# Quarter-array fp32 products in attention, paired value tokens and weights loaded in thirds

### What does this kernel compute?

```python
# q, k, v: (2, 8, 768, 64) fp32; block 32, window 16
k_sum = k.reshape(B, H, nb, block, D).max(axis=3)
v_sum = v.reshape(B, H, nb, block, D).mean(axis=3)
scores_l = where(|i - j| < window, scale * q @ k.T, -1e9)
scores_s = scale * q @ k_sum.T + log(block)
a = softmax(concat([scores_l, scores_s]))
x = a @ concat([v, v_sum])                    # reshaped to (1536, 512)
g = x @ w_gate;  y = (silu(g) * (x @ w_val)) @ w_out           # d_ff 1536
h = y @ w_in                                                   # d_ff 2048
P = a0 + a1*h + a2*h**2 + a3*h**3
Q = 1 + |b0|*|h| + |b1|*h**2
out = (P / (Q + 1e-6)) @ w_out2
```

### What was edited?

A query or key half is turned by eight fp32 products of 64 output partitions with the identity as moving operand, instead of four 128-wide transposes, so that each head lands on the partitions of its side. One copy then takes a whole bank: ScalarE copies even tokens, VectorE odd ones. The block diagonal and its zeroes are gone: each head's scores are a product on a 64x64 quarter of the array. GpSimd adds even and odd value tokens of a tile, and one product per tile makes the sums. There are four slots for tiles instead of three, and four banks in the first turns. Idle bf16 products run at the start and among the first turns. Gate and value weights load in three column parts, the later two and the output weights from the end of attention. At the join of the layers the second hidden product of layer two comes before the last output product of layer one, and VectorE and ScalarE take up the first quotients earlier.

```diff
-NAT = 3
+NAT = 4
...
-        q_diag = carve(2 * GT * HP * P).rearrange("p (s i h c) -> p s i h c", s=2, i=GT, h=HP)
+        q_T = carve(2 * HP * TILE).rearrange("p (s h c) -> p s h c", s=2, h=HP)
...
+        def bank_number(n):
+            return (4, 5, 2, 6)[n % 4] if n < 2 * len(FIRST_TURNS) else 4 + n % 2
...
-        WEIGHTS_BEHIND = [5, 7, 9, 10, 15, 17, 18, 19, 20]
+        WEIGHTS_BEHIND = [11, 14, 17]
...
+            def load_part(i):
+                at = slice(i * FP, (i + 1) * FP)
+                sp.dma_start(gv_raw[:, 0:KT, at], gate_cols[:, :, at]).then_inc(w1_in[i], 16)
+                sp.dma_start(gv_raw[:, KT:2 * KT, at], val_cols[:, :, at]).then_inc(w1_in[i], 16)
...
+            load_part(1)
             sp.wait_ge(scores_ready, N_G)
-            sp.dma_start(w1o_slots, out_rows).then_inc(w1o_in, 16)
+            sp.dma_start(w1o_slots[:, 0:2, :], out_rows[:, 0:2, :]).then_inc(w1o_in[0], 16)
+            sp.dma_start(w1o_slots[:, 2:FT1, :], out_rows[:, 2:FT1, :]).then_inc(w1o_in[1], 16)
+            for i in range(2, W_PARTS):
+                load_part(i)
...
+            def pair_values(b, t):
+                m = number["v", b, t]
+                slot = nat[m % NAT]
+                pool.wait_ge(nat_in[m % NAT], 16 * (m // NAT + 1))
+                nc.gpsimd.tensor_tensor(slot[:, :, 0, :], slot[:, :, 0, :], slot[:, :, 1, :],
+                                        ALU.add).then_inc(v_paired, 1)
...
-            pool.wait_ge(sums_placed, KS)
-            for a in range(2):
-                nc.gpsimd.memset(off_diagonal(1, a), 0.0).then_inc(q_zeroed[1], 1)
-            pool.wait_ge(q_zeroed[1], 2)
+            for t in range(NTILE):
+                pair_values(0, t)
...
+                if NG - 4 <= g < NG - 4 + NTILE:
+                    pair_values(1, g - (NG - 4))
...
                     if kind == "k":
-                        for i in range(2 if b or r == 0 else 1):
-                            nc.scalar.copy(kT[b % 2][r * D:(r + 1) * D, :, t * TILE + i:(t + 1) * TILE:2],
-                                           bank[i * D:(i + 1) * D]).then_inc(k_copied, 1)
+                        nc.scalar.copy(kT[b % 2][:, :, t * TILE:(t + 1) * TILE:2], bank).then_inc(k_copied[0], 1)
                     else:
...
-                        nc.scalar.mul(on_diagonal(n, 0, r), bank[0:D].rearrange("p h (i c) -> p i h c", i=GT),
-                                      SCALE).then_inc(q_copied[0], 1)
+                        nc.scalar.mul(q_T[:, n % 2, :, 0:TILE:2], bank, SCALE).then_inc(q_copied[0], 1)
...
+            cut_high2(0)
+            cut_high2(1)
+            rational_starts(0)
+            cut_high2(2)
+            rational_starts(1)
+            first_reciprocal(0)
...
             numerator(0)
+            numerator(1)
+            quotient(0)
             y1_low(NBLK - 1)
...
+            def keep_going(times):
+                for _ in range(times):
+                    mm(psum[:, 7, :], idle[:, 0:P], idle[:, 0:TOKENS], start=True, stop=True)
+
+            pe.wait_ge(idle_ready, 1)
+            keep_going(8)
...
-                    mm(vs_bank(n)[TK:KEYS], avg[:, t, :], slot[:, :, r, :], start=(t + r == 0),
-                       stop=(t == NTILE - 1 and r == 1)).then_inc(v_summed, 1)
+                    if r == 0:
+                        pe.wait_ge(v_paired, NTILE * b + t + 1)
+                        mm(vs_bank(n)[TK:KEYS], avg[:, t, :], slot[:, :, 0, :], start=(t == 0),
+                           stop=(t == NTILE - 1)).then_inc(v_summed, 1)
                     return
                 for h in range(HP):
-                    last = tr(qk_bank(n)[:, h, :], slot[:, 2 * h + r].rearrange("p r d -> p (r d)"), ident[:])
+                    for a in range(2):
+                        last = mm(qk_bank(n)[a * D:(a + 1) * D, h, :], slot[:, 2 * h + a, r, :], ident[:],
+                                  start=(h == 0), stop=(h == HP - 1))
...
                 for h in range(HP):
-                    last = mm(bank[:, h, 0:KEYS], q_diag[:, (g // GT) % 2, g % GT, h, :], k_win[:, g % KS, h, :],
-                              start=False, stop=(h == HP - 1))
+                    for a in range(2):
+                        side = slice(a * D, (a + 1) * D)
+                        last = mm(bank[side, h, 0:KEYS], q_T[side, g // GT % 2, h, at], k_win[side, g % KS, h, :],
+                                  start=False, stop=(h == HP - 1))
...
             into_hidden2(0)
+            into_hidden2(1)
             out1(NBLK - 1, FT1 // 2 - 1, 1, final=True)
-            for m in range(1, N2 + LAG):
+            for m in range(2, N2 + LAG):
```

More of the change, by code:

```diff
@@ L114, in attention_and_two_layers @@
         v_win = carve(VS * DM).rearrange("p (s n) -> p s n", s=VS)
-        q_diag = carve(2 * GT * HP * P).rearrange("p (s i h c) -> p s i h c", s=2, i=GT, h=HP)
+        q_T = carve(2 * HP * TILE).rearrange("p (s h c) -> p s h c", s=2, h=HP)
         nat = [place.rearrange("p (h r d) -> p h r d", h=H, r=2)
-               for place in (carve(2 * DM), raw[:, 0:2 * DM], w1o_raw[:, k_win_end:k_win_end + 2 * DM])]
+               for place in (carve(2 * DM), carve(2 * DM), raw[:, 0:2 * DM],
+                             w1o_raw[:, k_win_end:k_win_end + 2 * DM])]
         probs = carve(3 * HP * KEYS).rearrange("p (s h c) -> p s h c", s=3, h=HP)
@@ L151, in vs_bank @@
         def vs_bank(n):
-            return psum[:, 4 + n % 2, :]
+            return psum[:, bank_number(n), :]
+        def bank_number(n):
+            return (4, 5, 2, 6)[n % 4] if n < 2 * len(FIRST_TURNS) else 4 + n % 2
         def qk_bank(n):
-            return psum[:, 4 + n % 2, :].rearrange("p (h c) -> p h c", h=HP)
+            return psum[:, bank_number(n), :].rearrange("p (h c) -> p h c", h=HP)
         acc = psum[:, 0:NT, :]
@@ L164, in r_bank @@
             return psum[:, 4 + m % 2, :]
+        W_PARTS = 3
+        FP = F1 // W_PARTS
+        assert FP % (2 * P) == 0
         ident_ready = sem("ident_ready")
-        q_zeroed = [sem(f"q_zeroed{i}") for i in range(2)]
+        idle_ready = sem("idle_ready")
         win_ready = sem("win_ready")
@@ L175, in attention_and_two_layers @@
         qk_ready = sem("qk_ready")
-        k_copied = sem("k_copied")
-        k_odd_copied = sem("k_odd_copied")
+        k_copied = [sem(f"k_copied{i}") for i in range(2)]
         k_summed = sem("k_summed")
         q_copied = [sem(f"q_copied{i}") for i in range(2)]
+        v_paired = sem("v_paired")
         v_summed = sem("v_summed")
@@ L192, in attention_and_two_layers @@
         xl_ready = sem("xl_ready")
-        w1_in = sem("w1_in")
-        w1o_in = sem("w1o_in")
+        w1_in = [sem(f"w1_in{i}") for i in range(W_PARTS)]
+        w1o_in = [sem(f"w1o_in{i}") for i in range(2)]
         w2_in_s = sem("w2_in_s")
@@ L239, in attention_and_two_layers @@
         K_STEPS = [2, 3, 4, 5, 6, 7]
-        WEIGHTS_BEHIND = [5, 7, 9, 10, 15, 17, 18, 19, 20]
-        START = [("k", n) for n in range(NTILE)] + [("q", 0)] + [("v", n) for n in range(NTILE - 1)]
+        WEIGHTS_BEHIND = [11, 14, 17]
+        FIRST_TURNS = [("k", n) for n in range(NTILE)] + [("q", 0)]
+        START = FIRST_TURNS + [("v", n) for n in range(NTILE - 1)]
         def halves(kind, n):
@@ L281, in nat_read, with half_copied @@
             kind, b, t = tile = tiles[m]
[L282 to L296, removed]
+            return (v_summed, NTILE * b + t + 1) if kind == "v" else (qk_ready, turned[(*tile, 1)] + 1)
+        def half_copied(kind, b, t, r):
+            return ({"k": k_copied, "q": q_copied}[kind][r], NTILE * b + t + 1)
+        bank_before = {n: max((i for i in range(n) if bank_number(i) == bank_number(n)), default=None)
+                       for n in range(len(passing))}
         def window_start(i):
@@ L321, in load_values @@
                              ).then_inc(v_in[g % VS], 16)
-            gate_rows = w_gate.rearrange("(m p) f -> m p f", p=P)
-            val_rows = w_val.rearrange("(m p) f -> m p f", p=P)
+            gate_cols = w_gate.rearrange("(m p) f -> p m f", p=P)
+            val_cols = w_val.rearrange("(m p) f -> p m f", p=P)
             out_rows = w_out.rearrange("(m p) n -> p m n", p=P)
             w1o_slots = w1o_raw.rearrange("p (m n) -> p m n", m=FT1)
+            def load_part(i):
+                at = slice(i * FP, (i + 1) * FP)
+                sp.dma_start(gv_raw[:, 0:KT, at], gate_cols[:, :, at]).then_inc(w1_in[i], 16)
+                sp.dma_start(gv_raw[:, KT:2 * KT, at], val_cols[:, :, at]).then_inc(w1_in[i], 16)
             def load_weights(n):
[L330 to L334, removed]
+                at = slice(0, FP)
+                if n == 0:
+                    sp.dma_start(gv_raw[:, 0:KT, at], gate_cols[:, :, at]).then_inc(w1_in[0], 16)
+                elif n == 1:
+                    sp.dma_start(gv_raw[:, KT:2 * KT, at], val_cols[:, :, at]).then_inc(w1_in[0], 16)
+                else:
```

(108 more changed lines are left out.)

### Where does the old version spend its time?

How to read it: one execution, slowest core, us unless ns; L and a number is a source line. 1 busy time by engine, 2 the same in 40 slices (tenths; PEclk the granted TensorE clock), 3 DMA queues, 4 the chain that set the end, 5 groups by cost and what they waited for, 6 DMA issues and landing times.

```text
span 666.9 us, 9451 instructions
## 1 busy us (share of the span) xinstructions
PE 643.2 (96%) x3288; PEld 526.0 (79%) x3288; DVE 397.9 (60%) x605; ACT 359.1 (54%) x721; POOL 361.2 (54%) x301
## 2 busy tenths in 40 slices
PE   5899999999999999999999997999999999999997
PEld 4587687888888888888888885888888888888885
DVE  5487774222224222224323337999889888888885
ACT  4398473222224222223222247788788777887774
POOL 5245364444444444444444435777667777777763
PEclk9999999999999999999999999999999999999999
DMA  7789587300000000000000060000010000010001
GB/s 196 170 228 284 141 252 292 146 0 0 0 0 1 0 0 0 0 0 0 0 0 0 0 220 1 1 0 2 0 64 0 1 1 0 6 59 0 1 0 63
DMA packets 44912, 35.54 MB, mean 53 GB/s; under 512 B 19792, under 2 KB 38224, under 8 KB 44368
## 3 DMA queue, kind: packets, MB, share of 16 engines
q1 hardware_dynamic: 44880, 35.13, 17.5%
HBM read 31.98 MB, written 3.15 MB: 53 GB/s over the span
## 4 chain that ended last, share of the span: by engine, by line
PE 87%; DVE 5%; ACT 4%; issue 2%; POOL 1%; DMA 1%; DVEq 0%; POOLq 0%
PE psum L957 16%; PE psum L958 16%; PE psum L959 16%; PE psum L1031 6%; PE psum L1033 6%; PE psum L1032 6%; PE psum L930 5%; PE psum L931 5%; PE psum L932 5%; PE psum L872 2%; PE psum L897 2%; ACT arena L533 1%; PE psum L919 1%; ACT raw L509 1%; DVE pT L736 1%
## 5 line engine op out<-in xcount | busy, mean ns | idle before, releaser
L957 PE MATMUL psum<-xh,w_in 128*128 128x512 f32 (+1 forms) x480 | 187.4, 390 | 5.2 <-DVE arena L811 3.8
L959 PE MATMUL psum<-xh,w_in 128*128 128x512 f32 (+1 forms) x480 | 186.8, 389 | 0.0
L958 PE MATMUL psum<-xl,w_in 128*128 128x512 f32 (+1 forms) x480 | 186.7, 389 | 0.0
L429 POOL TENSOR_TENSOR w_o<-raw,w_o 128x512 fp32r<-128x512 f32 x84 | 108.8, 1296 | 118.5 <-ACT w_o L567 85.6
L751 DVE TENSOR_TENSOR arena<-psum,arena 128x512 f32<-128x512 f32 x36 | 24.9, 691 | 189.3 <-PE psum L959 189.3
L429 POOL TENSOR_TENSOR w_in<-raw,w_in 128x1024 fp32r<-128x1024 f32 x36 | 86.2, 2395 | 71.4 <-ACT w_in L525 71.4
L957 PEld LDWEIGHTS psum<-xh,w_in 128*128 128x128 f32 x480 | 90.1, 188 | 24.8 <-POOL w_in L429 5.1
L959 PEld LDWEIGHTS psum<-xh,w_in 128*128 128x128 f32 x480 | 90.1, 188 | 19.0
L958 PEld LDWEIGHTS psum<-xl,w_in 128*128 128x128 f32 x480 | 90.1, 188 | 18.4
L567 ACT CAST w_o<-raw 128x512 fp32r (+1 forms) x36 | 22.3, 623 | 126.2 <-PE psum L932 126.2
L484 POOL TENSOR_TENSOR arena<-arena 128x512 f32<-128x512 f32 x48 | 62.2, 1296 | 47.2 <-ACT arena L625 47.2
(11 more groups left out here) (84 smaller groups left out, 1059.0 us busy)
## 6 DMA issues: line engine op xcount, KB each, us to landing
raw<-in_moe_w_out SPq DMA_DIRECT2D x2, 3072.0 KB, 12.1
arena<-in_v SPq DMA_DIRECT2D x24, 192.0 KB, 4.5
arena<-in_moe_w_in SPq DMA_DIRECT2D x1, 4096.0 KB, 14.4
raw<-in_moe_w_gate SPq DMA_DIRECT2D x4, 768.0 KB, 6.5
raw<-in_moe_w_val SPq DMA_DIRECT2D x4, 768.0 KB, 5.1
out<-raw SPq DMA_DIRECT2D x12, 256.0 KB, 2.2
raw<-in_q SPq DMA_DIRECT2D x5, 512.0 KB, 4.8
raw<-in_v SPq DMA_DIRECT2D x4, 512.0 KB, 5.3
```

The costliest lines, as they stand in the source:

```text
L429: nc.gpsimd.tensor_tensor(dst[LO], src, dst[HI].bitcast(F32), ALU.subtract).then_inc(lo_done, 1)
L957: mm(bank, wh, xh[:, m, tok], start=(m == 0), stop=False)
L958: mm(bank, wh, xl[:, m, tok], start=False, stop=False)
L959: last = mm(bank, wl, xh[:, m, tok], start=False, stop=(m == KT - 1))
```

### How fast was the old version?

| | |
|---|---|
| median of 3 runs | 669.64 us (668.98 to 672.7) |
| profiled execution, its own time | 668.89 us |
| its span in the trace | 666.9 us |
| TensorE busy | 643.2 us (96%) |
| VectorE / ScalarE / GpSimd busy | 397.9 / 359.1 / 361.2 us |
| TensorE, 20 to 110 us | 84.0 of 90 us busy |
| ScalarE, 20 to 110 us | 59.4 of 90 us busy |
| DMA engines' mean busy share, 20 to 50, 50 to 80, 80 to 110 us | 0.83, 0.89, 0.75 |

### Did it help?

Faster: a run takes 0.73% less time than it did.

The changed kernel took 666.38 us (median of 8 runs, 665.62 to 667.32) against 671.06 us for the kernel before on the same chip: a ratio of 0.9927, with a 95% interval of 0.9907 to 0.9946. That is 4.7 us less, where about 12 us less had been forecast. The profiled execution has a span of 663.6 us against 666.9 us.

What follows compares the result with a forecast made beforehand. TensorE was taken as the limit in the turning steps and gapless behind attention, so only attention, start and join could move; savings at these and the weights, less the query steps' cost, gave about -12 us: 658 us, range 649 to 668.

Steps and rivals of the forecast that it cites:

- Weights leaving attention: Attention: first-layer weights no longer load among its crowded transfers, forecast to save 1 us.
- Steps that turn keys or queries: Attention: key steps, lighter on ScalarE and heavier on TensorE, -1.5 us; about ten query steps, +3 us.
- The size of a turned half: Attention, TensorE: sixteen half-width products overlap and take about 1.1 us instead of 0.66, so a half grows by 0.4 us.
- Scores on quarters of the array: Attention, TensorE: scores as sixteen instructions over disjoint quarters of the array stay near 0.95 us.
- The strongest way to be slower: Attention: 64x64 fp32 products don't overlap; scores +0.8 us in 24 steps, halves +0.4, ending near 680 us; any slowdown over 0.5%: 0.10.
- Start and first value sums: Start of attention: warm first turns and scores, split copies, -3.5 us; half the first batch's value-sum instructions go, -2.7 us.
- Value sums of the second batch: Attention, second batch: half of twelve value-sum instructions go while GpSimd's additions hide, -2.7 us.
- The join: Join of the two layers: TensorE's wait for VectorE's numerator goes, covered by reordered products, -3.8 us.

### Why the forecast had the right sign and more than twice the size

**Main cause of the measured outcome.** The kernel became 4.7 us faster (3.3 us in the profiled spans). Attention gave 3.6 us and the new order at the join of the two layers 3.7 us, but 4.0 us were lost between them. There ScalarE waited 2.99 us for 2.5 MB of output weights before a cut of input weights that doesn't need them; TensorE ran dry for 3.0 us. Then a product of 512 columns took 0.79 us and six more 0.43 us each, where the kernel before took 0.50 us and 0.23 us, while the mean granted clock from 115 to 120 us was 0.78. That is 3.0 us and about 1.5 us of slow products, and the kernel before had had a wait of 0.5 us in the same place: 4.0 us. With only this wait moved behind that cut, and every transfer as it was, the kernel took 661.65 us, 0.985 of the kernel before against 0.993 for the change, and its span fell by 4.0 us. The Trainium skill (TensorE: Matmul & The Clock Gate, What's actually happening) says that an idle array goes back to 1.2 GHz and must be busy again to get 2.4 GHz; the trace agrees here, with 0.43 us per product behind the idle stretch. Not every wait had this effect: behind a wait of 3.81 us at the join the kernel before went on at 0.23 us per product, with a granted clock of 1.00.

**Weights leaving attention, forecast at -1 us: -0.2 us in attention, and +4.0 us behind it.** This is the step that failed. It priced the crowded transfers of attention (a DMA share of 0.75 to 0.89) as a cost, and never asked where the moved megabytes would land, nor which engine waits for them in what order. With the weights loaded as before, attention took only 0.2 us more over 20 steps: the crowded queue had cost next to nothing. The 4.0 us are the price of one wait that stands too early, not of the later transfers: with the wait moved, it took 8.84 us from the first output product to that of the next pair, against 12.99 us in the changed kernel and 8.98 us before. Nor was loading the weights as before a cure: that kernel's span was only 0.4 us below the changed kernel's. In the shorter attention its last value weights came late, and TensorE waited 1.75 us at 93 us and went on at the lower clock.

**Steps that turn keys or queries, forecast at -1.5 us and +3 us, together +1.5 us: +3.5 us.** Behind step 0, six key halves and eight query halves are turned, and three steps turn one of each, so the two terms can't be told apart. Steps 0 to 8, with ten halves, lost 2.8 us, steps 8 to 10 lost 0.8 us, and steps 12 to 15 gained 0.15 us. The forecast expected more from relieving ScalarE, whose two copies of 0.63 us per key half became one, than key halves would cost on TensorE. But of the 25.8 us of steps 0 to 8 before, TensorE was busy for 23.9 us and ScalarE for 23.3 us. A faster ScalarE could give back no more than TensorE's 1.9 us of idle time, and gave 1.4 us; the ten turned halves, at 0.44 us more each, cost 4.4 us. Steps with a single key half show it at their own scale: two of the three took 2.84 and 2.85 us before, with TensorE busy throughout, 0.44 us above a plain step, and 3.29 and 3.28 us after. Made twice, a half cost 1.75 us, and each step with one half grew from 3.28 to 4.16 us, the full 0.87 us per half. So the eight half-width products in place of four transposes are paid in full, but for idle time that they fill. In part the steps were saved by TensorE's waits for VectorE's copy of the turned probabilities, which fell from 3.5 us in nine places to 1.3 us in two.

**The size of a turned half, forecast at +0.4 us: +0.44 us.** This held, and so did its basis, the overlap of neighbouring 64-column tiles. The Trainium skill (TensorEngine Tiling (Array Packing), Gotcha 2: Feature Incompatibilities) says that column tiling excludes transpose mode for fp32 input. No run here tries that: four transposes became eight ordinary products with the identity, sixteen instructions.

**Scores on quarters of the array, forecast unchanged: unchanged.** Sixteen instructions took 0.97 us where eight took 0.95 us, and plain steps kept their 2.4 us. The strongest way to be slower, that such products would not overlap, did not come about.

**Start and first value sums, forecast at -6.2 us: -4.5 us.** The value sums gave their part: 5.4 us of products became 2.8 us. The start gave 1.9 us of the 3.5 us forecast for it. Its mechanism was right: the eight idle products ran while keys were loaded, and the first scores went at full rate (0.97 us instead of 1.83 us). But the turns of a tile of keys, at full rate and with twice the products, took 1.97 us where they had taken 1.94 us. And the sum left out the four pairs of idle products among the turns, 0.54 us each on TensorE's path. Without them the first scores started 1.4 us earlier, and the first output product 1.3 us earlier.

**Value sums of the second batch, forecast at -2.7 us: -2.7 us.** Steps 10 to 12 went from 10.34 to 7.67 us; GpSimd's additions stayed hidden.

**The join, forecast at -3.8 us: -3.7 us.** This held. Put alone into the kernel before, the new order made the part from the second pair's first output product to the end 3.7 us shorter, as in the changed kernel: 5.9 us of TensorE's waits in the second layer became 2.3 us. The 3.8 us wait went; three waits for the first quotients, 2.3 us in all, took part of it back, and smaller waits that went made up for most of that.

What stays open: the difference of the medians is 4.7 us and that of the profiled spans 3.3 us. The profiled execution of the kernel before was a fast one (668.89 us, 2.2 us below its median), that of the changed kernel less so (0.8 us below), and this makes up the 1.4 us. The one of the kernel before had a mean granted clock of 1.000, while twenty further executions of that kernel, beside the experiments, had 0.987 to 0.997; the changed kernel had 0.997 in all eight of its own. Where the kernel before loses clock in those executions was not looked at, and a part of the gain in the medians may lie there. The fourth slot for tiles, the four banks of the first turns and the eight idle products at the start were not tried alone.

### What carries over to other kernels?

When transfers are moved, follow each engine's waits in program order: a wait belongs directly in front of the first instruction that reads what it guards, because an engine that waits early holds back work whose data has long been there. A gap on an engine at its limit costs itself and, on TensorE, can cost slow products behind it too. And before a copy is made cheaper to spare one engine, read how long the other one, at its limit, is idle in those steps: that is all the relief can give back, and work added to the engine at its limit is paid in full beyond it.

### What did the runs show of the hardware?

- fp32 products on disjoint quarters of the array overlap: 16 instructions of 120 columns took 0.97 us, 0.06 us each, against 0.12 us for each of the eight on the whole array.
- Waits of 1.75 us and of 3.0 us on TensorE were each followed by a slow first product and six of 512 columns at the lower clock level, and a wait of 3.81 us in the kernel before was followed by none. The four pairs of idle products meant to hold the clock among the first turns were not needed in the run without them: its first scores still took 0.97 us.
- With weights loading in attention, at a mean DMA share of 0.87 instead of 0.64, 20 steps took 65.0 us instead of 64.8 us; and 384 GB/s behind attention cost no time by itself once the early wait was moved.
